# Rearranging the opening and the first group of a three-stage fp32 kernel, with the attention state in quarter arrays

**Trace summary.** How to read it: one execution, slowest core, us unless ns; L and a number is a source line. 1 busy time by engine, 2 the same in 40 slices (tenths; PEclk the granted TensorE clock), 3 DMA queues, 4 the chain that set the end, 5 groups by cost and what they waited for, 6 DMA issues and landing times.

```text
span 1094.3 us, 19183 instructions
## 1 busy us (share of the span) xinstructions
PE 1037.0 (95%) x5733; PEld 855.3 (78%) x5734; DVE 706.6 (65%) x722; ACT 560.5 (51%) x898; POOL 686.7 (63%) x505
## 2 busy tenths in 40 slices
PE   6889989999999999999999999569999999999995
PEld 5668868888888888888888887558888888888884
DVE  4899997778877887787778776753424335244221
ACT  3666667556755665566557766223424324234211
POOL 3679878878987898779877998423424233244121
PEclk9889989999999999999999999679999999999998
DMA  9411201111111111111111004335415052450100
GB/s 341 185 40 40 77 9 70 40 39 56 60 38 38 63 52 38 41 68 44 38 38 38 1 1 154 116 109 193 162 54 193 26 192 73 157 192 29 39 28 16
DMA packets 29815, 87.18 MB, mean 80 GB/s; under 512 B 4300, under 2 KB 4428, under 8 KB 27216
## 3 DMA queue, kind: packets, MB, share of 16 engines
q1 hardware_dynamic: 21440, 67.82, 17.5%
q0 software_dynamic: 4880, 12.59, 3.4%
q10 hardware_dynamic: 3456, 6.29, 1.5%
HBM read 76.20 MB, written 13.89 MB: 82 GB/s over the span
## 4 chain that ended last, share of the span: by engine, by line
PE 83%; DVE 9%; issue 3%; ACT 2%; POOL 1%; DMA 1%; ACTq 0%; SPq 0%; DVEq 0%; POOLq 0%
PE bank L535 21%; PE bank L668 15%; PE bank L690 15%; PE bank L545 14%; PE bank L549 7%; DVE work L1074 4%; PE bank L677 2%; PE bank L490 2%; PE bank L512 2%; PE bank L508 2%; PE bank L574 1%; PE bank L652 1%; DVE work L1084 1%; PE bank L503 1%; PE bank L564 1%
## 5 line engine op out<-in xcount | busy, mean ns | idle before, releaser
L1074 DVE RECIPROCAL work<-work 128x256 f32<-128x256 f32 x192 | 328.6, 1732 | 44.1 <-POOL work L929 44.1
L929 POOL TENSOR_TENSOR work<-work 128x512 f32<-128x512 f32 x96 | 139.6, 1454 | 85.6 <-ACT work L757 85.5
L545 PE MATMUL bank<-wout_hi,g_hi 128*128 128x512 f32 x384 | 156.5, 408 | 1.0 <-issue 1.0
L545 PE MATMUL bank<-wout_lo,g_hi 128*128 128x512 f32 x384 | 151.1, 394 | 0.0
L989 POOL DMA_INDIRECT out<-e_y_sb,slot_token x29 | 29.7, 1023 | 193.0 <-ACT e_y_sb L881 191.8
L937 POOL TENSOR_TENSOR work<-work 128x512 f32<-128x512 f32 x96 | 132.4, 1379 | 7.5
L934 POOL TENSOR_TENSOR work<-work 128x512 f32<-128x512 f32 x96 | 130.4, 1358 | 8.7 <-ACT work L765 7.1
L941 POOL TENSOR_TENSOR g_lo<-work,g_hi 128x512 fp32r<-128x512 f32 x96 | 127.4, 1327 | 10.6 <-ACT g_hi L772 10.6
L772 ACT CAST g_hi<-work 128x512 fp32r<-128x512 f32 x96 | 59.9, 624 | 132.4 <-DVE work L1084 105.1
L668 PE MATMUL bank<-w_parts,x_hi 128*128 x464 | 123.2, 398 | 2.9 <-DVE x_lo L1270 2.9
L690 PE MATMUL bank<-w_parts,h_hi 128*128 x464 | 118.2, 397 | 2.2 <-DVE h_lo L1277 2.2
(11 more groups left out here) (149 smaller groups left out, 1800.5 us busy)
## 6 DMA issues: line engine op xcount, KB each, us to landing
raw<-in_moe_w SPq DMA_DIRECT2D x16, 2048.0 KB, 9.1
att<-in_heads SPq DMA_DIRECT2D x20, 1024.0 KB, 4.8
x_scratch<-tile_rows ACTq DMA_DIRECT2D x24, 256.0 KB, 2.2
win_raw<-in_moe_w_in SPq DMA_DIRECT2D x8, 512.0 KB, 11.4
wout_raw<-in_moe_w_out SPq DMA_DIRECT2D x8, 512.0 KB, 13.9
first_att<-in_heads SPq DMA_DIRECT2D x6, 512.0 KB, 8.6
att<-in_heads SPq DMA_DIRECT2D x2, 512.0 KB, 5.2
rows<-x_scratch,slot_token POOLq DMA_INDIRECT x32, 3.4
```

The costliest lines, as they stand in the source:

```text
L545: nc.tensor.matmul(acc[c][:], g_hi[:, f % 2, c * P:(c + 1) * P], wt[:, f, :], start=(f == 0 and n == 0), stop=False)
L929: nc.gpsimd.tensor_tensor(h_den[:, s], h_den[:, s], h_q2[:, s], ALU.add).then_inc(den_ready, 1)
L1074: nc.vector.reciprocal(den, den).then_inc(recip_done, 1)
```

**Old kernel.**

| what | value |
|---|---|
| median of 3 runs | 1095.89 us (1095.53 to 1095.96) |
| profiled execution | 1096.08 us, span 1094.3 us |
| granted TensorE clock, mean of the span | 0.972 |
| TensorE busy | 1037.0 us, 95% of the span |
| VectorE busy | 706.6 us, 65% |
| GpSimd busy | 686.7 us, 63% |
| ScalarE busy | 560.5 us, 51% |

**Computes.**

```python
gamma = 1.0 - 2.0 ** (-5.0 - np.arange(H))
for t in range(S):
    state = gamma * state + einsum('bhd,bhe->bhde', k[:, :, t], v[:, :, t])
    y[:, :, t] = einsum('bhd,bhde->bhe', q[:, :, t], state) / sqrt(D)
...
h = x @ w_in
P = a[0] + a[1] * h + a[2] * h**2 + a[3] * h**3
Q = 1.0 + abs(b[0]) * abs(h) + abs(b[1]) * h**2
g = P / (Q + 1e-06)
x2 = g @ w_out
```

**Patch.** The low parts of the weights, subtracted on VectorE but for two pieces, are shared with GpSimd: `win_lo` pieces 0, 1, 4 and 6 and `wout_lo` pieces 0, 3, 5 and 7 are GpSimd's, and the later ones are spread over the steps of the first group by two tables. In the opening VectorE takes each chunk's mask, state update, copy and low part in the chunks' order, and the weights after them; the first `mm1` step takes its three terms in another order. The bias goes from the last steps of the first group to steps 4, 5 and 7. The block diagonal `state_bd` and its copy on ScalarE are gone: `state` is read as it lies, in matmuls of 64 rows by 64 columns, with heads paired as h and h + 4 instead of neighbours, `y` in the first half of two banks and the state's update in the second half of one. The reset at a sequence's start moves from the first to the second state instruction (`keepnext`). The update waits for `y_ready`.

The diff, without declarations and with little context:

```diff
 CONST_COLS = 0
-for _name, _cols in (("causal", 128), ("vdecay", 8), ("chunkdecay", 4), ("keep", 24), ("ident", 128),
+for _name, _cols in (("causal", 128), ("vdecay", 8), ("chunkdecay", 4), ("keepnext", 24), ("ident", 128),
                      ("before", 128), ("ones", 128), ("iota128", 128), ("iota32", 32),
...
-        def split_wout_low(eng, i):
+        def split_wout_low(eng, i, done):
             eng.wait_ge(wout_hi_done, i + 1)
             _, raw, hi, lo = wout_pieces[i]
-            eng.tensor_tensor(lo, raw, hi.bitcast(F32), ALU.subtract).then_inc(wout_lo_done, 1)
+            eng.tensor_tensor(lo, raw, hi.bitcast(F32), ALU.subtract).then_inc(done, 1)
+        POOL_WIN, VECTOR_WIN = (0, 1, 4, 6), (2, 3, 5, 7)
+        POOL_WOUT, VECTOR_WOUT = (0, 3, 5, 7), (1, 2, 4, 6)
+        WIN_AT = {0: 4, 1: 5, 2: 6, 3: 7}
+        WOUT_AT = {2: 2, 4: 3, 6: 4, 8: 5, 9: 6, 11: 7}
...
-        def wout_piece_at(f):
-            return (f + 3) // 2 if f % 2 and (f + 3) // 2 < WCH else None
...
+            def y_of(bank, o, j):
+                half = j % 2
+                return bank[o][half * D:(half + 1) * D, j // 2 * P:(j // 2 + 1) * P]
+            def wait_state(g, c):
+                if isinstance(g, int) and g == 0 and c == 0:
+                    pe.wait_ge(zeroed, 1)
+                else:
+                    pe.wait_ge(state_ready, opened(at(g, GC, c)))
...
                 bank = banks_of(g, c)
+                if not isinstance(g, int):
+                    wait_state(g, c)
                 pe.wait_ge(probs_ready, opened(at(g, 2 * GC, 2 * c + 2)))
                 pe.wait_ge(v_scaled, opened(at(g, GC, c + 1)))
-                for p in range(PAIRS):
+                for j in range(PAIRS):
                     for o in range(2):
-                        t = nc.tensor.matmul(bank[0][o * D:(o + 1) * D, p * D:(p + 1) * D],
-                                             k[:, 2 * p + o, :], v[:, 2 * p + o, :], start=True, stop=True)
-                t.then_inc(update_ready, 1)
-                for p in range(PAIRS):
+                        h = o * PAIRS + j
+                        nc.tensor.matmul(bank[0][o * D:(o + 1) * D, 2 * P + j * D:2 * P + (j + 1) * D],
+                                         k[:, h, :], v[:, h, :], start=True, stop=True)
+                for o in range(2):
+                    for j in range(PAIRS):
+                        nc.tensor.matmul(y_of(bank, o, j), v[:, o * PAIRS + j, :], probs[:, o, j, :],
+                                         start=(j < 2), stop=False, skip_group_check=True)
+                if isinstance(g, int):
+                    wait_state(g, c)
+                for n in range(PAIRS // 2):
                     for o in range(2):
-                        nc.tensor.matmul(bank[1][o * D:(o + 1) * D, p * P:(p + 1) * P], v[:, 2 * p + o, :],
-                                         probs[:, o, p, :], start=(p == 0), stop=False, skip_group_check=True)
-                pe.wait_ge(bd_ready, opened(at(g, 2 * GC, 2 * c + 2)))
-                for p in range(PAIRS):
-                    t = nc.tensor.matmul(bank[1][:, p * P:(p + 1) * P], state_bd[:, p, :], qT[:, p, :], start=False,
-                                         stop=(p == PAIRS - 1), skip_group_check=True)
+                        r = slice(o * D, (o + 1) * D)
+                        for j in (2 * n, 2 * n + 1):
+                            t = nc.tensor.matmul(y_of(bank, o, j), state[r, j, :], qT[r, j, :], start=False,
+                                                 stop=(n == PAIRS // 2 - 1), skip_group_check=True)
                 t.then_inc(y_ready, 1)
...
                 fs = slice(f * P, (f + 1) * P)
-                for n, (wt, xt) in enumerate(((win_hi, x1_hi), (win_lo, x1_hi), (win_hi, x1_lo))):
-                    if n == 1 and opening and f == 0:
-                        pe.wait_ge(win_lo_pool, 2)
-                        pe.wait_ge(win_lo_dve, 2)
-                    if n == 1 and opening and f == FT // 2:
-                        pe.wait_ge(win_lo_dve, WCH - 2)
-                    if n == 2 and f == 0:
+                terms = [(win_hi, x1_hi), (win_lo, x1_hi), (win_hi, x1_lo)]
+                if opening and f == 0:
+                    terms = [(win_hi, x1_hi), (win_hi, x1_lo), (win_lo, x1_hi)]
+                for n, (wt, xt) in enumerate(terms):
+                    if wt is win_lo and opening and f % (FT // 2) == 0:
+                        pe.wait_ge(win_lo_pool, 2 if f == 0 else len(POOL_WIN))
+                        pe.wait_ge(win_lo_dve, 2 if f == 0 else len(VECTOR_WIN))
+                    if xt is x1_lo and f == 0:
                         pe.wait_ge(x1_lo_ready, opened(at(g, GC, GC)))
...
             pe.wait_ge(opened_all, 1)
-            for piece, c in ((scores, 0), (scores, 1), (output, 0), (scores, 2), (output, 1), (scores, 3), (output, 2),
+            for piece, c in ((scores, 0), (output, 0), (scores, 1), (scores, 2), (output, 1), (scores, 3), (output, 2),
                              (output, 3)):
...
                     slots(2 * f + 1, g, router, attention)
-                    if first and f % 2 == 0:
-                        pe.wait_ge(wout_lo_done, f // 2 + 1)
+                    if first and f // 2 in POOL_WOUT and f % 2 == 0:
+                        pe.wait_ge(wout_lo_pool, POOL_WOUT.index(f // 2) + 1)
+                    if first and f // 2 in VECTOR_WOUT and f % 2 == 0:
+                        pe.wait_ge(wout_lo_dve, VECTOR_WOUT.index(f // 2) + 1)
                     mm2(g, f)
...
-            def place_state(g, c):
-                act.wait_ge(state_ready, opened(at(g, GC, c)))
-                act.wait_ge(y_ready, opened(at(g, GC, c)))
-                for o in range(2):
-                    r = slice(o * D, (o + 1) * D)
-                    nc.scalar.activation(state_bd[r, :, o * D:(o + 1) * D], state[r], ACT.Copy,
-                                         scale=C("keep", r)[:, bass.ds(at(g, GC, c), 1)]).then_inc(bd_ready, 1)
...
-            act.wait_ge(zeroed, 2)
-            act.wait_ge(const_in, 16)
-            place_state(0, 0)
-            place_state(0, 1)
-            place_state(0, 2)
+            split_x1(0, [0])
+            split_x1(0, [1])
             split_win(0)
-            split_x1(0, [0])
+            split_x1(0, [2])
             split_win(1)
-            place_state(0, 3)
-            split_x1(0, [1])
             split_win(2)
             split_win(3)
-            split_x1(0, [2])
             split_x1(0, [3])
...
             split_wout(1)
+            split_win(WIN_AT[0])
             for f in range(LAG):
...
                 router = None if first else (copy_x2T, nothing)
-                attention = None if last else (place_state, nothing, nothing)
+                attention = None
                 if not first:
...
                     slots(2 * f + 1, g, router, attention)
-                    if first and f < WCH // 2:
-                        split_win(WCH // 2 + f)
-                    if first and wout_piece_at(f) is not None:
-                        split_wout(wout_piece_at(f))
+                    if first and f + 1 in WIN_AT:
+                        split_win(WIN_AT[f + 1])
+                    if first and f + 1 in WOUT_AT:
+                        split_wout(WOUT_AT[f + 1])
                     if f + LAG == FT - 1 and not last:
...
                 split_win_low(pool, i, win_lo_pool)
+            split_wout_low(pool, 0, wout_lo_pool)
             for f in range(LAG - 1):
...
                     tile(low, f + 1, g, last)
+                    if first and WIN_AT.get(f) in POOL_WIN:
+                        split_win_low(pool, WIN_AT[f], win_lo_pool)
+                    if first and WOUT_AT.get(f) in POOL_WOUT:
+                        split_wout_low(pool, WOUT_AT[f], wout_lo_pool)
...
             nc.vector.memset(state[:], 0.0).then_inc(zeroed, 1)
-            nc.vector.memset(state_bd[:], 0.0).then_inc(zeroed, 1)
-            dve.wait_ge(zeroed, 2)
+            dve.wait_ge(zeroed, 1)
             dve.wait_ge(const_in, 16)
...
             def update_state(g, c):
-                dve.wait_ge(update_ready, opened(at(g, GC, c + 1)))
-                dve.wait_ge(bd_ready, opened(at(g, 2 * GC, 2 * c + 2)))
-                nc.vector.scalar_tensor_tensor(state[:], state[:], C("keep")[:, bass.ds(at(g, GC, c), 1)],
-                                               banks_of(g, c)[0][:, 0:PAIRS * D].rearrange("d (p e) -> d p e", p=PAIRS),
-                                               ALU.mult, ALU.add).then_inc(state_added, 1)
+                dve.wait_ge(y_ready, opened(at(g, GC, c + 1)))
+                nc.vector.tensor_tensor(state[:], state[:],
+                                        banks_of(g, c)[0][:, 2 * P:].rearrange("d (p e) -> d p e", p=PAIRS),
+                                        ALU.add).then_inc(state_added, 1)
                 dve.wait_ge(state_added, opened(at(g, GC, c + 1)))
```

(52 more changed lines are left out.)

**After the run.** The edit hardly moved the run time (+0.24%).

The changed kernel takes 1097.51 us (median of 20 runs, 1095.51 to 1099.89) against 1095.68 us before (median of 20): ratio 1.0024, 95% interval 1.0016 to 1.0031. The profiled execution took 1098.94 us, with a span of 1097.1 us.

What follows compares the result with a forecast made beforehand. TensorE was taken to set the pace after a serial 30 us opening, with waits in the first group. Gains of 1 (opening) + 9 (first group) + 6 (quarter arrays) = 16 us gave 1080 us, range 1072 to 1089 us.

Steps and rivals of the forecast that it cites:

- the credit of 9 us for the first group: First group: five subtractions off VectorE and earlier bias remove most of two TensorE pauses, 14.6 us; credited 9, GpSimd being filled.
- the wait at the change to the second group: End of first group: TensorE's 3.70 us wait for the second group's input, behind the bias work; moving the bias removes most.
- A gain of 1 us: Opening: VectorE's chain stays and ScalarE loses the state copies, saving 1 us.
- The quarter arrays: All groups: sixteen overlapping quarter-array state matmuls replace eight, saving 0.4 us in each of 20 chunks, 8 us; counted 6.
- The prediction's strongest way to the other side: Quarters don't overlap, adding 2 us, and filled GpSimd delays products, some 3 us net: 1101 us; slower given 0.05.

**Why the prediction was wrong.**

**The main cause.** The five weight subtractions that went to GpSimd inside the first group's steps ate the whole gain. With these five alone put back to VectorE the kernel took 1089.89 us instead of 1097.51, and was 0.6% faster than the kernel before (ratio 0.9939, 0.9916 to 0.9961). With the sixth, that of the opening, put back as well it took 1088.43 us; with the sixth put back and the five left on GpSimd, 1094.98.

**The step that failed** was the credit of 9 us for the first group. The prediction saw that TensorE lost 14.6 us there to the wait for the fifth chunk's mask, the wait for the second group's input and the lower clock behind both, saw that GpSimd was already busy 44.9 of 55 us, and took a discount for it. But a discount presumes that VectorE stays the engine that sets the pace. In fact GpSimd set it: the steps of the first group, from its first product to the first copy of its sums, took 137.1 us instead of 131.5, a loss of 5.6 us where a gain of 9 was counted. With the five put back they took 130.3 us, and with all six put back 128.9, less than before; so the transfer itself gained nothing, and what gained in this group was the rest of the change. The groups of instructions from 46 to 140 us show it (count, then busy us and mean ns, then the engine's idle time before them), first GpSimd's subtractions after:

```profile
L285 POOL TENSOR_TENSOR wout_lo<-wout_raw,wout_hi 128x1024 fp32r<-128x1024 f32 x3 | 7.4, 2463 | 0.0
L280 POOL TENSOR_TENSOR win_lo<-win_raw,win_hi 128x1024 fp32r<-128x1024 f32 x2 | 5.4, 2724 | 0.0
```

then VectorE's reciprocal and its subtractions before, and after:

```profile
L1074 DVE RECIPROCAL work<-work 128x256 f32<-128x256 f32 x26 | 45.1, 1736 | 1.2 <-POOL work L929 1.2
...
L287 DVE TENSOR_TENSOR wout_lo<-wout_raw,wout_hi 128x1024 fp32r<-128x1024 f32 x6 | 10.7, 1790 | 1.0 <-ACT wout_hi L728 1.0
L282 DVE TENSOR_TENSOR win_lo<-win_raw,win_hi 128x1024 fp32r<-128x1024 f32 x4 | 6.5, 1628 | 1.0 <-ACT win_hi L724 1.0
```

```profile
L1087 DVE RECIPROCAL work<-work 128x256 f32<-128x256 f32 x26 | 45.0, 1738 | 6.5 <-POOL work L934 6.5
...
L285 DVE TENSOR_TENSOR wout_lo<-wout_raw,wout_hi 128x1024 fp32r<-128x1024 f32 x3 | 4.4, 1474 | 0.0
L280 DVE TENSOR_TENSOR win_lo<-win_raw,win_hi 128x1024 fp32r<-128x1024 f32 x2 | 3.6, 1804 | 0.0
```

The five cost GpSimd 12.8 us (7.4 + 5.4), while VectorE got rid of 9.2 us (17.2 of ten against 8.0 of five). And VectorE could not use what it gained: its reciprocal, the next link behind GpSimd's addition of the denominator, waited 6.5 us for that addition instead of 1.2. The rational function passes through GpSimd four times per step, and VectorE or TensorE waits for the results. The chain of waits over these 94 us holds the five subtractions with 7.7% and 5.7%, which is 12.6 us: nearly their whole length lay on it. GpSimd was busy 88.84 us of the 94, against 78.22 before and 82.66 with the five put back. The 15.8 us that were free before are more than the five needed, so a count of free time would have let them pass.

**Moving work to GpSimd also holds up VectorE.** Where only VectorE worked, two subtractions took 2.34 us, in the opening with GpSimd idle; with GpSimd subtracting beside it the same two took 4.53 us, and TensorE's first product waited 1.75 us for them. In the same way two small operations of the bias took 0.36 us each while GpSimd stood still (in the kernel before) and 1.38 and 1.33 us while it worked without a pause (in the changed one). The Trainium skill, SBUF — State Buffer, section Who interferes with whom, says that a VectorE instruction with two inputs in SBUF contends with a GpSimd instruction that reads SBUF, and that the port pair they share is an exclusive lock; these rows agree. How much of the loss is this and how much is the plain length of GpSimd's own work was not separated.

**The bias was a side cause.** It was forecast that making the router's bias earlier in the first group would remove most of the wait at the change to the second group. The wait there became one for the low part of the input, 3.33 us instead of 3.70, and the bias stood ahead of two attention steps that TensorE then waited for, 2.10 and 4.97 us. With the bias alone put back the kernel took 1093.45 us, 4.1 us less. But with it moved to steps between the attention, still in the group, it took 1098.08 us, and once the subtractions were on VectorE its place did not show (1088.43 us with the bias early, 1090.70 with it late, overlapping runs). In these runs it cost time only while the subtractions were on GpSimd.

**The opening.** A gain of 1 us was forecast, because ScalarE no longer copies the state, and the first product did start 1.3 us earlier, but it then waited for `win_lo`, and the first output product started at 46.88 us instead of 45.92. With the subtraction of the opening back on VectorE it starts at 44.05 us.

**The quarter arrays** were sized right. 0.4 us less per chunk by the sum, cut to 0.3 by a discount that no row supported, were forecast, and 0.31 measured: the mechanism was right, and that the discount fitted so well was luck. Groups 2 to 6, which hold sixteen of the twenty chunks (4.8 us of the forecast 6), took 518.1 to 518.3 us in the changed kernel and in its six variants alike, against 522.8 before. These 4.5 us made up for the 4.3 us by which the first group ended later.

**The prediction's strongest way to the other side** had named the cause, GpSimd filled up, but with a net loss of 3 us and tied to quarters that don't overlap, and gave slower a chance of 0.05. It happened although the quarters overlap. What stays open is the rest of the median's 1.8 us: the profiled executions are level at the end of the sixth group and differ by 3.0 us in the unchanged last stage, which differed by as much between other kernels with that same stage. The time goes with the granted clock: of the changed kernel's twenty runs the four with a mean granted clock of 0.972, that of the kernel before, took 1095.51 to 1096.70 us, and the fourteen at 0.965 to 0.969 took 1096.99 to 1099.89. Whether the change itself lowers the clock of these is not shown.

**What to carry to other kernels.**

Before work is moved from a busy engine to a less busy one, look at whether the receiver is a link of the same chain, not at its free share: here 18% free time on GpSimd was no room, because VectorE or TensorE waits for the results of its operations in every step. Price the moved work at the receiver's own rate (2.35 us against 1.17 for the same subtraction), and add what the receiver's operations do to the giver. When a change has several parts and the sum is near nothing, put back one part at a time: here one part that gained 4.5 us and one that lost more were both real.

**What the runs showed of the hardware.**

For this subtraction of 128 x 1024 fp32, GpSimd took 2.35 us undisturbed and VectorE 1.17 (2.34 us for two, in the run with nothing on GpSimd beside it). The Trainium skill, GPSIMD Engine Reference, opening paragraphs, has VectorE roughly twice as fast at ordinary elementwise arithmetic, and the trace agrees. Timeline of VectorE after (in the opening, and at a piece of the bias in the group), then of GpSimd after in the opening:

```profile
29.97 4.53 DVE L280 TENSOR_TENSOR win_lo<-win_raw,win_hi 128x1024 fp32r<-128x1024 f32 x2
...
92.39 1.38 DVE L1140 TENSOR_TENSOR bias_term<-is_modality,mod_bias_sb 128x192 f32<-128x192 f32 x1
93.81 1.33 DVE L1144 TENSOR_TENSOR bias_sb<-bias_sb,bias_term 128x192 f32<-128x192 f32 x1
```

```profile
26.55 2.35 POOL L280 TENSOR_TENSOR win_lo<-win_raw,win_hi 128x1024 fp32r<-128x1024 f32 x1 [2.62 <-ACT win_hi L743]
30.15 3.27 POOL L285 TENSOR_TENSOR wout_lo<-wout_raw,wout_hi 128x1024 fp32r<-128x1024 f32 x1 [1.25 <-ACT wout_hi L747]
```

VectorE's two subtractions take 4.53 us and GpSimd's one, in the same time, 3.27 instead of 2.35: both engines lose. One by one VectorE's take 1.21 us from 29.97 and 3.40 us from 31.11, and GpSimd's ends at 33.42, 2.3 us behind the end of VectorE's first and 1.1 us ahead of the end of its second. The last two are about the lengths that each takes alone (2.35 and 1.17 us), so in this stretch the two engines took turns. Timeline of VectorE with GpSimd idle beside it, in the run with only the opening's subtraction put back, and in the kernel before at its second piece of the bias:

```profile
29.50 2.34 DVE L280 TENSOR_TENSOR win_lo<-win_raw,win_hi 128x1024 fp32r<-128x1024 f32 x2
```

```profile
141.46 0.36 DVE L1126 TENSOR_TENSOR bias_term<-is_modality,mod_bias_sb 128x192 f32<-128x192 f32 x1
141.85 0.36 DVE L1130 TENSOR_TENSOR bias_sb<-bias_sb,bias_term 128x192 f32<-128x192 f32 x1
```

With GpSimd idle the two subtractions take 2.34 us, and the two operations of the bias 0.36 us each, not 1.38 and 1.33.

Sixteen matmuls of 64 rows by 64 columns ran in 0.60 us, against 0.98 for sixteen of 128 by 64 with the same 128 columns of data. The Trainium skill, TensorEngine Tiling (Array Packing), section Tiling Modes, lists four independent tiles for this shape and two for the other. The trace shows more overlap with quarters than with halves, though not twice as much, which would be 0.49 us.
